# Second matmul of full tiles: 512 columns per weight load, halves added by VectorE, three h banks

## The diff under test

The high and low parts of w2 lie next to each other per chunk, so that one matmul with the high part of h as weights writes 512 columns: h_hi*w2_hi into the first half of a bank, h_hi*w2_lo into the second. A second matmul adds h_lo*w2_hi (256 columns) to the first half. Each half of 128 tokens has a bank of its own (5 and 3), so the h ring has three banks. VectorE scales the first half of a bank into y_sb and then adds the scaled second half, with a semaphore between the two; it does so for the first 128 tokens as soon as these are done. The tail tiles keep their second matmul. The high and low parts of xT lie interleaved by chunk.

```diff
-        w2_hi = sb("w2_hi", [P, 2, FC, C], F32R)
-        w2_lo = sb("w2_lo", [P, 2, FC, C], F32R)
+        w2_both = sb("w2_both", [P, 2, FC, 2, C], F32R)
...
-        xT_hi = sb("xT_hi", [P, CC, SUB * P], F32R)
-        xT_lo = sb("xT_lo", [P, CC, SUB * P], F32R)
+        xT_both = sb("xT_both", [P, CC, 2, SUB * P], F32R)
+        xT_hi, xT_lo = (xT_both[:, :, i, :] for i in range(2))
...
-        HRING = 4
+        HRING = 3
+        y_big = (ps[:, 5, :], ps[:, 3, :])
 
         def h_ps(c, t):
             return ps[:, c % HRING, 0:t]
...
+        def w2_piece_of(half, r, i):
+            n = FC // WPIECES
+            return w2_both[:, r, i * n:(i + 1) * n, half, :]
+
+        def w2_raw_piece(r, i):
+            n = FC // WPIECES
+            return w2_raw[:, r, i * n:(i + 1) * n, :]
...
-                nc.scalar.activation(wpiece(w2_hi, r, i), raw[:, r, W + i * WP:W + (i + 1) * WP], ACT.Copy).then_inc(L.w2_hi_ready, 1)
+                nc.scalar.activation(w2_piece_of(0, r, i), w2_raw_piece(r, i), ACT.Copy).then_inc(L.w2_hi_ready, 1)
...
-                    last = V.tensor_tensor(wpiece(w2_lo, r, i), raw[:, r, W + i * WP:W + (i + 1) * WP], wpiece(w2_hi, r, i), op=ALU.subtract)
+                    last = V.tensor_tensor(w2_piece_of(1, r, i), w2_raw_piece(r, i), w2_piece_of(0, r, i), op=ALU.subtract)
...
+            def take_big_y(L, n, big):
+
+                dve.wait_ge(L.y_copied, n)
+                V.tensor_copy(y_id[:, :], tag_now[:, :, 1])
+                for s in range(SUB):
+                    gate = tag_now[:, s, 0:1]
+                    dve.wait_ge(L.tile_done if s == SUB - 1 else L.half_done, n)
+                    V.tensor_scalar(y_sb[:, s, :], y_big[s][:, 0:C], gate, None, op0=ALU.mult).then_inc(y_main, 1)
+                    dve.wait_ge(y_main, big * SUB + (s + 1))
+                    last = V.scalar_tensor_tensor(y_sb[:, s, :], y_big[s][:, C:], gate, y_sb[:, s, :], op0=ALU.mult, op1=ALU.add)
                 last.then_inc(L.y_ready, 1)
...
-                        take_y(L, n)
+                        take_big_y(L, n, big)
...
                         for c in range(FC):
                             if s == 0:
                                 pe.wait_ge(h_ready[c], big)
-                            for at, (h, w) in enumerate(PARTS):
-                                last = T.matmul(y_ps[:, s * C:(s + 1) * C], h_halves[h][:, c, s * P:(s + 1) * P], w2_halves[w][:, par, c, :],
-                                                start=(c == 0 and at == 0), stop=(c == FC - 1 and at == len(PARTS) - 1))
+                            h_at = (slice(None), c, slice(s * P, (s + 1) * P))
+                            T.matmul(y_big[s], h_hi[h_at], w2_both[:, par, c, :, :], start=c == 0, stop=False)
+                            last = T.matmul(y_big[s][:, 0:C], h_lo[h_at], w2_both[:, par, c, 0, :], start=False, stop=c == FC - 1)
                             if m == 0 and s * FC + c == 8:
                                 y_rank(n)
-                        if s == SUB - 1:
-                            last.then_inc(L.tile_done, 1)
+                        last.then_inc(L.tile_done if s == SUB - 1 else L.half_done, 1)
```

More of the change, by code:

```diff
@@ L155, in build @@
         h_t = arena[:, 4 * W:4 * W + SUB * FC * P].rearrange("p (s c t) -> p s c t", s=SUB, c=FC)
-        xT_hi = sb("xT_hi", [P, CC, SUB * P], F32R)
-        xT_lo = sb("xT_lo", [P, CC, SUB * P], F32R)
+        xT_both = sb("xT_both", [P, CC, 2, SUB * P], F32R)
+        xT_hi, xT_lo = (xT_both[:, :, i, :] for i in range(2))
+        xt_by_d = "p (d t) -> p d t"
         yT = aT
         spare = [w[:, 1].rearrange("p d f -> p (d f)")[:, B * CC * ROW:] for w in (w1_hi, w1_lo)]
-        spare += [t[:, :, :].rearrange("p d t -> p (d t)") for t in (xT_hi, xT_lo)]
+        spare += [xT_both[:, :, :, :].rearrange("p d i t -> p (d i t)")]
         junk = [t[:, i * C:(i + 1) * C] for t in spare for i in range(t.shape[1] // C)][0:G]
@@ L319, in build @@
             L.tail_h_ready = sem(f"tail_h_ready_{m}")
-            L.tail_half_done = sem(f"tail_half_done_{m}")
+            L.half_done = sem(f"half_done_{m}")
             L.raw_in = [sem(f"raw_in{r}_{m}") for r in range(2)]
@@ L329, in build @@
         tags_copied = sem("tags_copied")
+        y_main = sem("y_main")
         yt_done = sem("yt_done")
@@ L502, in w2_used @@
                     if e % 2 == 0:
-                        sp.wait_ge(L.tail_half_done, e // 2 + 1)
+                        sp.wait_ge(L.half_done, e // 2 + 2)
                     else:
@@ L606, in _ @@
             pool.sem_inc(square_used, 2)
+            pool.sem_inc(y_main, 2 * SUB)
             for L in layers:
@@ L609, in _ @@
                 pool.sem_inc(L.tile_done, 1)
+                pool.sem_inc(L.half_done, 1)
                 pool.sem_inc(L.y_copied, 1)
@@ L627, in split_w2_lo @@
                     hold(pool, L.w2_hi_ready, i * WPIECES + (w + 1))
-                    last = nc.gpsimd.tensor_tensor(wpiece(w2_lo, r, w), raw[:, r, W + w * WP:W + (w + 1) * WP], wpiece(w2_hi, r, w),
-                                                   op=ALU.subtract)
+                    last = nc.gpsimd.tensor_tensor(w2_piece_of(1, r, w), w2_raw_piece(r, w), w2_piece_of(0, r, w), op=ALU.subtract)
                 last.then_inc(L.w2_split, 1)
@@ L807, in take_xT @@
                 act.wait_ge(L.xt_done, n)
-                nc.scalar.activation(xT_hi[:, :, :].rearrange("p d t -> p (d t)"), xt_ps, ACT.Copy).then_inc(L.xT_hi, 1)
+                nc.scalar.activation(xT_hi, xt_ps.rearrange(xt_by_d, d=CC), ACT.Copy).then_inc(L.xT_hi, 1)
             def take_yT(n):
@@ L857, in _ @@
                 if m == 0:
-                    act.wait_ge(L.tail_half_done, TP)
+                    act.wait_ge(L.half_done, TP + 1)
                     load_tail_w1(act, 1, 1)
@@ L1163, in take_xT @@
                 V.tensor_copy(tag_next[:, :, :], x_in[:, :, GATE:IDC + 1])
-                V.tensor_tensor(xT_lo[:, :, :].rearrange("p d t -> p (d t)"), xt_ps,
-                                xT_hi[:, :, :].rearrange("p d t -> p (d t)"), op=ALU.subtract).then_inc(L.xT_ready, 1)
+                V.tensor_tensor(xT_lo, xt_ps.rearrange(xt_by_d, d=CC), xT_hi, op=ALU.subtract).then_inc(L.xT_ready, 1)
             def take_y(L, n):
@@ L1173, in take_y @@
                     last = V.tensor_scalar(y_sb[:, s, :], y_ps[:, s * C:(s + 1) * C], tag_now[:, s, 0:1], None, op0=ALU.mult)
+                last.then_inc(L.y_ready, 1)
+            def take_big_y(L, n, big):
[7 more added lines that the diff above has]
+                    last = V.scalar_tensor_tensor(y_sb[:, s, :], y_big[s][:, C:], gate, y_sb[:, s, :], op0=ALU.mult, op1=ALU.add)
                 last.then_inc(L.y_ready, 1)
@@ L1269, in behind @@
                     unless_last(dve, pair, par, do)
-                    take_y(L, dve.snap(tile))
+                    take_big_y(L, dve.snap(tile), dve.snap(big))
                 def body(n, big, pair, par, t, start):
@@ L1443, in _ @@
             tile, big = pe.alloc_register("pe_tile"), pe.alloc_register("pe_big")
-            w1_halves, w2_halves = (w1_hi, w1_lo), (w2_hi, w2_lo)
-            x_halves, h_halves = (xT_hi, xT_lo), (h_hi, h_lo)
+            w1_halves, x_halves = (w1_hi, w1_lo), (xT_hi, xT_lo)
             for m, L in enumerate(layers):
@@ L1466, in tail_w2_sub @@
                         last = T.matmul(y_ps[:, s * C:(s + 1) * C], h_t[:, s, c, :], tail_w2[i][:, c, :], start=c == 0, stop=c == FC - 1)
-                    last.then_inc(L.tile_done if s == SUB - 1 else L.tail_half_done, 1)
+                    last.then_inc(L.tile_done if s == SUB - 1 else L.half_done, 1)
                 def nothing_for(dst, signal):
@@ L1496, in _ @@
                             pe.wait_ge(L.tail_h_ready, 2 * SUB * (n - 1) + 2 * s + 2)
-                            nothing_for(y_ps[:, s * C:(s + 1) * C], L.tile_done if s == SUB - 1 else L.tail_half_done)
+                            nothing_for(y_ps[:, s * C:(s + 1) * C], L.tile_done if s == SUB - 1 else L.half_done)
                         if m == 0 and s == 0:
```

## The program it belongs to

```python
# q, k, v: (2, 5056, 256); tokens N = 10112, D = 256, experts E = 8, F = 1024; all float32
qn = q / (norm(q, axis=1) + 1e-6); kn = k / (norm(k, axis=1) + 1e-6)
a = softmax(kn.T @ qn / tau)              # (256, 256) per batch
x = (v @ a).reshape(10112, 256)
# layer 0: cosine router; layer 1: x @ w_gate router with sigmoid output gate. In both:
for e in range(8):
    mask = argmax(logits) == e
    h = maximum(x[mask] @ w1[e], 0)       # (tokens, 1024)
    out[mask] = gate[mask] * (h @ w2[e])  # (tokens, 256)
```

## Where the time went without the edit

| quantity | before |
|---|---|
| time, median of 3 | 1380.24 us |
| span of the profiled execution | 1379.8 us |
| TensorE matmul busy | 1270.0 us (92%) |
| TensorE weight load busy | 1240.5 us (90%) |
| VectorE busy | 727.7 us (53%) |
| ScalarE busy | 495.1 us (36%) |
| GpSimd busy | 344.5 us (25%) |
| mean granted TensorE clock | 0.966 |
| share of the chain that ended last, L1511 (first matmul) | 32% |
| share of the chain that ended last, L1527 (second matmul) | 31% |

### Its profile

How to read it: one execution, slowest core, us unless ns; L and a number is a source line. 1 busy time by engine, 2 the same in 40 slices (tenths; PEclk the granted TensorE clock), 3 DMA queues, 4 the chain that set the end, 5 groups by cost and what they waited for, 6 DMA issues and landing times.

```text
span 1379.8 us, 28565 instructions
## 1 busy us (share of the span) xinstructions
PE 1270.0 (92%) x10126; PEld 1240.5 (90%) x10127; DVE 727.7 (53%) x2522; ACT 495.1 (36%) x1179; POOL 344.5 (25%) x475
## 2 busy tenths in 40 slices
PE   7997845999999999899999975999999999999996
PEld 6887734999999999899999975899999999999996
DVE  5678861265655656555556561244444454444453
ACT  5557741333232334233323331233333232333332
POOL 1005773122122121221221222222222221222232
PEclk9999976999999999899999987999999999999998
DMA  8756555941111111211111108731111112111112
GB/s 308 285 207 220 178 206 192 326 153 44 39 39 47 31 47 39 85 46 39 39 44 34 47 24 286 268 101 46 40 45 46 43 47 101 46 39 45 46 56 72
DMA packets 76534, 139.67 MB, mean 101 GB/s; under 512 B 8868, under 2 KB 55855, under 8 KB 75472
## 3 DMA queue, kind: packets, MB, share of 16 engines
q1 hardware_dynamic: 51712, 88.49, 19.8%
q0 software_dynamic: 12288, 31.74, 6.2%
q10 hardware_dynamic: 12496, 18.97, 4.0%
HBM read 103.11 MB, written 38.57 MB: 103 GB/s over the span
## 4 chain that ended last, share of the span: by engine, by line
PE 75%; DMA 3%; issue 2%; DVE 1%; POOL 1%; ACT 1%; SPq 1%; ACTq 0%; POOLq 0%; DVEq 0%
PE ps L1511 32%; PE ps L1527 31%; PE ps L1420 3%; PE ps L1434 3%; PE ps L1457 2%; PE ps L1466 2%; DMA arena<-in_moe_w_dram 2%; PE ps L1427 1%; POOL dispatched L614 1%; POOL w_lo L628 0%; ACT w_hi L754 0%; DMA x_in_even<-dispatched 0%; DVE w_lo L1013 0%; ACT w_hi L749 0%; DMA dispatched<-y_out,y_pos_i 0%
## 5 line engine op out<-in xcount | busy, mean ns | idle before, releaser
L886 ACT ACTIVATE h_hi<-ps 128x256 fp32r<-128x256 f32 x624 | 238.9, 385 | 645.8 <-PE ps L1511 613.2
L1278 DVE SCALAR_TENSOR_TENSOR h_lo<-ps,h_hi 128x256 fp32r<-128x256 f32 x624 | 263.9, 424 | 203.5 <-ACT h_hi L886 195.5
L1511 PE MATMUL ps<-xT_hi,w_hi 128*128 128x256 f32 x1248 | 361.4, 290 | 8.4 <-DVE h_lo L1278 7.1
L1527 PE MATMUL ps<-w_hi,h_hi 128*128 128x256 f32 x1248 | 362.8, 291 | 0.0
L1511 PE MATMUL ps<-xT_hi,w_lo 128*128 128x256 f32 x1248 | 353.8, 283 | 0.0
L1511 PE MATMUL ps<-xT_lo,w_hi 128*128 128x256 f32 x1248 | 353.6, 283 | 0.0
L1527 PE MATMUL ps<-w_hi,h_lo 128*128 128x256 f32 x1248 | 352.8, 283 | 0.0
L1527 PE MATMUL ps<-w_lo,h_hi 128*128 128x256 f32 x1248 | 352.8, 283 | 0.0
L1511 PEld LDWEIGHTS ps<-xT_hi,w_hi 128*128 128x128 f32 x1248 | 237.9, 191 | 9.3 <-DVE h_lo L1278 7.8
L1527 PEld LDWEIGHTS ps<-w_lo,h_hi 128*128 128x128 f32 x1248 | 239.1, 192 | 0.0
L1527 PEld LDWEIGHTS ps<-w_hi,h_hi 128*128 128x128 f32 x1248 | 238.8, 191 | 0.0
(11 more groups left out here) (221 smaller groups left out, 1649.9 us busy)
## 6 DMA issues: line engine op xcount, KB each, us to landing
x_in<-dispatched SPq DMA_DIRECT2D x80, 264.0 KB, 2.8
arena<-in_moe_w_dram SPq DMA_DIRECT2D x14, 1024.0 KB, 10.9
raw<-in_moe_w_dram ACTq DMA_DIRECT2D x10, 1024.0 KB, 7.1
arena<-in_q_dram SPq DMA_DIRECT2D x13, 640.0 KB, 4.9
arena<-in_k_dram SPq DMA_DIRECT2D x13, 640.0 KB, 6.9
raw<-in_moe_w_dram SPq DMA_DIRECT2D x8, 1024.0 KB, 8.9
v_sb<-in_moe_w_dram SPq DMA_DIRECT2D x8, 1024.0 KB, 7.9
v_sb<-in_v_dram SPq DMA_DIRECT2D x4, 1280.0 KB, 7.4
```

The costliest lines, as they stand in the source:

```text
L886: nc.scalar.activation(h_hi[:, c, :], h_ps(c, SUB * P), ACT.Relu).then_inc(h_hi_ready[c], 1)
L1278: V.scalar_tensor_tensor(h_lo[:, c, :], h_ps(c, SUB * P), 0.0, h_hi[:, c, :], op0=ALU.max, op1=ALU.subtract).then_inc(h_ready[c], 1)
L1511: last = T.matmul(h_ps(c, SUB * P), w1_halves[w][:, par, d, c * P:(c + 1) * P], x_halves[x][:, d, :], start=(d == 0 and at == 0), stop=(d ...
L1527: last = T.matmul(y_ps[:, s * C:(s + 1) * C], h_halves[h][:, c, s * P:(s + 1) * P], w2_halves[w][:, par, c, :], start=(c == 0 and at == 0) ...
```

## Forecast, written ahead of the run

TensorE was taken to bound both stages of a full tile. From 1380.2 us, 14.8 us saved by merged matmuls and 1.5 us added for small stalls gave 1367 us, 8 times in 10 between 1360 and 1376 us.

## Timing with the edit

The edit hardly moved the run time (-0.22%).

The changed kernel takes 1378.62 us (median of 20 runs, 1373.78 to 1381.06); the kernel before took 1380.93 us beside it (20 runs). The ratio is 0.9978, 95% interval 0.9971 to 0.9986: 2 to 4 us faster, where 13 us were forecast.

The account below looks back on a forecast made before the run.

Parts of the forecast that it names:

- That the merged matmuls save 14.8 us, 12 ns per chunk: Second matmul of full tiles: one of three load and matmul pairs goes, 0.344 for 0.356 us per chunk, 14.8 us saved.
- the forecast's doubt: Second matmul: the 12 ns scale with columns, nothing gained, near 1381 us; within 0.2% had chance 0.09.
- That the ring of three costs only small stalls, 1.5 us in all: Three h banks: 0.17 us left at the fifth h group; stalls there, at expert changes and beside routing work cost 1.5 us.
- The whole term: Small stalls at the three-bank ring, at expert changes and where routing work crowds VectorE: 1.5 us added.
- The rival, a ring of three that makes every tile wait: Semaphore and added VectorE work: 0.3 us or more in each of 78 tiles, 23 us, 1389 us; slower by over 0.2%: 0.10.
- That VectorE's added work on y stays off the path: Tile end: first half's y moves under the second half's matmuls; two operations of about 0.43 us remain, next h_lo no later.

## Looking back

### Why the prediction was wrong

The change was forecast to bring 13 us and brought 2 to 4. **The main cause is the h ring cut from four banks to three: in the kernel before, that cut alone made 1381.3 us into 1386.8 us (+5.5 us), and the changed kernel with its fourth bank back (half of y sharing a bank that is free by then) took 1372.6 instead of 1378.6 us (-6.0 us).** The last two times were measured apart; each set against the kernel before that ran beside it, the fourth bank is worth 6.8 us (9.1 us gained for 2.3).

- *That the merged matmuls save 14.8 us, 12 ns per chunk: right, with a size slightly high.* The traces give 13.1 us, 12 ns per chunk (one of the 1248 steps of 128 hidden units and 128 tokens) in the second layer and 8 to 9 ns in the first. A pair of load and matmul of 256 columns keeps its distance of 0.12 us, and 512 columns take 0.23 us, less than two such pairs. Undoing seven eighths of the merge cost 8 to 9 us with three banks and 9.1 us with four. So the forecast's doubt, that the 12 ns might go with the columns and nothing be gained, did not come true. Most of the first layer's lower saving lies in the first 128 tokens of a tile, where it saves 0.035 us against 0.087 us in the second layer; why is not explained.

- *That the ring of three costs only small stalls, 1.5 us in all: the step that failed.* The forecast looked at a tile in the middle of an expert, found 0.17 us to spare at the fifth h group, and was right there: median h stages are as long as before (7.383 for 7.378 us, 6.044 for 6.055 us). It gave the first tile of an expert one word in a sum of 1.5 us and did not look at one. There ScalarE waits until the weights are split and issues the load of the next ones before it takes any h; TensorE runs ahead by exactly the banks of the ring, and one bank is one h group of 0.71 us. With the ring alone cut, the wait is 0.7 us longer in the three places that had one before, and two others, the first full tiles of the layers, have a new one of 0.6 and 0.5 us. In the whole trace the waits for h_lo rose from 7.1 to 9.9 us (7.1 to 10.4 us with only the ring cut), and in 5 places instead of 3. The whole term, forecast as 1.5 us together with all other small stalls, measured 5.5 to 6.8 us for the ring alone.

- *The rival, a ring of three that makes every tile wait, had the ring right and the place wrong.* It let each of 78 tiles wait 0.3 us, for 23 us. None in the middle of an expert did.

- *What the forecast had no term for: the clock behind the waits.* At the change of expert in the first layer the changed kernel waits 3.1 us and the granted clock of the 15 us from 560 is 0.66; with four banks it waits 2.4 us there and the clock stays 1.00 (558 to 573). At the first change of expert in the second layer the wait of 2.85 us was followed by matmuls at the 1.2 GHz level, two in 0.79 us, and the wait of 2.15 us with four banks was not. The length of the wait does not decide it alone: at the last change of expert the clock fell with four banks after 1.97 us (0.83 over ten microseconds) and not with three after 2.67 us, and in the kernel before, with four banks, it fell after waits of 1.92 and 1.74 us in the second layer. Over the timed runs the mean granted clock is 0.9630 in the changed kernel and 0.9663 with the fourth bank back, which makes about 102 us and 92 us at half the clock (twice one minus the clock, times the span). Ten microseconds more at half the clock cost at most 5 us. With 3.3 us of longer waits (9.9 for 6.6 us) that covers the 6.0 us between the two kernels. The Trainium skill, "TensorE: Matmul & The Clock Gate", section "HAM oscillation — how this bites in real kernels", describes such a pattern for longer waits, for DMA: the next matmuls run at half clock, and half of the time spent there is lost. The traces agree in that each of these falls begins in such a wait or within 1.1 us of its end; why it follows one wait and not another, they don't show. The share of clock and wait in the 6 us is an estimate; no run held one of them fixed.

- *That VectorE's added work on y stays off the path: right inside an expert, wrong at the end of a layer.* In the steady tile two operations of 0.48 us follow the tile's end, as one group of 0.87 us did before. Behind a layer's last tile VectorE splits weights first and takes y late, both halves at once, with four operations for two. At the end of the first layer that was 0.86 us in the kernel before (timeline):

```profile
820.36 0.86 DVE L1173 TENSOR_SCALAR y_sb<-ps,tag_now 128x256 f32<-128x256 f32 x2
821.27 1.11 PE L1427 MATMUL ps<-ident,y_sb 128*128 128x128 f32 x4 [5.77 <-DVE y_sb L1173]
```

  and 1.9 us in the changed kernel, with TensorE waiting for it in both:

```profile
821.31 0.47 DVE L1193 TENSOR_SCALAR y_sb<-ps,tag_now 128x256 f32<-128x256 f32 x1
821.82 0.48 DVE L1195 SCALAR_TENSOR_TENSOR y_sb<-ps,tag_now,y_sb 128x256 f32<-128x256 f32 x1
822.22 0.47 DVE L1193 TENSOR_SCALAR y_sb<-ps,tag_now 128x256 f32<-128x256 f32 x1
822.73 0.48 DVE L1195 SCALAR_TENSOR_TENSOR y_sb<-ps,tag_now,y_sb 128x256 f32<-128x256 f32 x1
823.27 1.11 PE L1449 MATMUL ps<-ident,y_sb 128*128 128x128 f32 x4 [6.88 <-DVE y_sb L1195]
```

  That is 1.0 us, and again about 1 us at the end of the kernel (from the last matmul's start to the end 14.5 us for 13.3 us). This is read from the traces and was not tried alone.

The sum, by the runs: 9.1 us for seven eighths of the merge make 10.4 us for all of it; less 6.0 us for the ring and 2.0 us for the two layer ends leaves 2.4 us, and 2.3 us were measured between the medians. That the two agree to 0.1 us is luck: each term is uncertain by 1 to 2 us, and the ring taken as 5.5 or 6.8 us would leave 2.9 or 1.6 us. The single profiles add one thing that stays open: the stretch before the first full tile, whose program is the same but for the layouts, was 5.6 us longer in the changed kernel's trace (first full tile at 289.4 for 283.8 us). The granted clock from 100 to 200 us was 0.91 there for 0.94. With only the layouts changed that tile began at 286.9 us and the time stayed within 1 us of before, and with four banks it began at 286.9 us in the kernel that was 9 us faster. With the merge undone it began at 285.6 us with three banks and 287.0 us with four. So it is not what took the gain; whether part of it belongs to the changed kernel is not settled.

### What to carry to other kernels

A ring of buffers that is deep enough in the steady state is judged by its worst place: find where the consumer stands still although its input is ready (here ScalarE at a change of expert, idle for 4.6 to 7.5 us; it is idle for about 5 to 6 us in every tile too, but there no h is waiting), and count each bank as that much work done ahead, 0.71 us here. When a change pays with a buffer, first look whether another one is free in turns: sharing a bank with a tile whose life does not overlap turned a gain of 0.2% into one of 0.7%. And work that is moved under another engine's time comes back to the path where that engine is late anyway, at ends of layers and of the kernel.

### What the runs showed of the hardware

At a granted clock of 1.00, fp32r matmuls of 256 columns, each with a weight load, start every 0.119 to 0.120 us, which is 12 to 13 ns over one column per cycle at 2.4 GHz (0.107 us); one of 512 columns holds TensorE for 0.231 us, 18 ns over its 0.213 us. The Trainium skill, "TensorE: Matmul & The Clock Gate", section "Wait — 56ns, not 53.3ns?", gives about 2.5 ns over the columns for back-to-back matmuls. The measured excess is larger in this stream, and it is not all gone when one load serves 512 columns: the forecast of the merge's saving from the starts in the kernel's own stream (14.8 us) came within 2 us of the 13.1 us in the traces. One from that figure would have left the merge only 3.1 us (2.5 ns for 1248 matmuls, an estimate from that page).
